# Scanning the first two units together at the start of an RWKV and MLP kernel

## The edit

GpSimd, VectorE, ScalarE and the SyncE queue get another order of the same work; no arithmetic changes. VectorE does the four scans and reciprocals of units 0 and 1 in window -2, one after the other. Unit 0's k and unit 1's w, b and a are loaded ahead of unit 0's score store. GpSimd issues the loads of the first four weight pieces in window -1 instead of -2, behind its multiplies. The two halves of the weight splits are spread over slots: ScalarE splits pieces 0 to 3 in slots 0 to 3 of window 0 (before: all four in slot 6 of window -1) and pieces 4 to 7 in slots 2 to 5 of window 1 (before: 0 to 3); VectorE does its part one slot later than before in both windows. a and b get more semaphores, so that loads of two units can be in flight.

```diff
-        a_loaded = [sem(f"a_loaded{i}") for i in range(2)]
-        b_loaded = sem("b_loaded")
+        a_loaded = [sem(f"a_loaded{i}") for i in range(4)]
+        b_loaded = [sem(f"b_loaded{i}") for i in range(2)]
...
         def pool_a(pool, n):
-            pool.wait_ge(a_loaded[c], 16 * (u + 1))
+            pool.wait_ge(a_loaded[n % 4], 16 * (u // 2 + 1))
...
         def gpsimd_program(pool):
...
-                if g == -2:
+                if g == -1:
                     pool.wait_ge(p_loaded, 32)
                     for i in range(4):
                         load_piece(pool, i)
...
         def sync_program(sp):
             load_w(sp, 0)
-            for g in range(-2, NU):
+            load_b(sp, 0)
+            load_a(sp, 0)
+            load_k(sp, 0)
+            load_w(sp, 1)
+            load_b(sp, 1)
+            load_a(sp, 1)
+            store_p(sp, 0)
+            load_p(sp, 0)
+            load_v_tok(sp, 0)
+            load_w(sp, 2)
+            store_p(sp, 1)
+            store_t(sp, 0)
+            load_t(sp, 0)
+            load_p(sp, 1)
+            load_late(sp, 0)
+            for g in range(NU):
...
         def scalar_program(act):
...
-                    elif s == 6 and g == -1:
-                        for i in range(4):
-                            split_hi(act, i)
-                    elif s < 4 and g == 1:
-                        split_hi(act, s + 4)
+                    if g == 0 and s < 4:
+                        split_hi(act, s)
+                    elif g == 1 and 2 <= s <= 5:
+                        split_hi(act, s + 2)
...
         def vector_program(dve):
...
-                    if s == 0 and later:
+                    if g == -2 and s == 0:
+                        for first in range(4):
+                            dve_decay(dve, first)
+                    elif s == 0 and later and now:
                         dve_decay(dve, n + 4)
...
-                    elif s == 4 and later:
+                    elif s == 4 and later and now:
                         dve_decay(dve, n + 5)
...
-                    if g == 0 and 1 <= s <= 4:
-                        split_lo(dve, s - 1)
-                    elif g == 1 and 2 <= s <= 5:
-                        split_lo(dve, s + 2)
+                    if g == 0 and 2 <= s <= 5:
+                        split_lo(dve, s - 2)
+                    elif g == 1 and 3 <= s <= 6:
+                        split_lo(dve, s + 1)
```

More of the change, by code:

```diff
@@ L271, in pool_b @@
             u, c = divmod(n, 2)
-            pool.wait_ge(b_loaded, 16 * (u + 1))
+            pool.wait_ge(b_loaded[u % 2], 16 * (u // 2 + 1))
             pool.wait_ge(inv_ready, n + 1)
@@ L347, in load_a @@
                     sp.dma_start(a_sb[:, n % 5].rearrange("p q t -> p (q t)"),
-                                 aF[u, :, c].rearrange("p q t -> p (q t)")).then_inc(a_loaded[c], 16)
+                                 aF[u, :, c].rearrange("p q t -> p (q t)")).then_inc(a_loaded[n % 4], 16)
         def load_b(sp, u):
@@ L354, in load_b @@
                 sp.dma_start(b_sb[:, u % 2].rearrange("p c q t -> p (c q t)"),
-                             bF[u].rearrange("p c q t -> p (c q t)")).then_inc(b_loaded, 16)
+                             bF[u].rearrange("p c q t -> p (c q t)")).then_inc(b_loaded[u % 2], 16)
         def load_k(sp, u):
@@ L477, in sync_program @@
                 store_y(sp, 2 * g + 1)
-                if g >= 1 and g % 2 == 1:
+                if g % 2 == 1:
                     load_x(sp, g // 2)
```

## What the kernel has to compute

```python
for t in range(S):                      # S = 768
    y[:, :, t] = einsum('bhd,bhde->bhe', rt, state)
    Sa = einsum('bhde,bhe->bhd', state, at)
    state = state * wt[:, :, None, :] - einsum('bhd,bhe->bhde', Sa, bt)
    state = state + einsum('bhd,bhe->bhde', vt, kt)
...
x = y.transpose(0, 2, 1, 3).reshape(3072, 320)
h = x @ w_in                            # 320 x 2048
x = maximum(0.01 * h, h) @ w_out        # 2048 x 320
gate = 1 / (1 + exp(-(x @ w_gate)))     # 320 x 1536
out = (gate * (x @ w_val)) @ w_out2     # 1536 x 320
```

## Baseline

| | |
|---|---|
| median of 3 runs | 1255.51 us |
| profiled execution | 1253.21 us, span 1251.5 us |
| TensorE busy | 1135.5 us, 91% |
| VectorE busy | 651.8 us, 52% |
| one split of an up piece on VectorE | 1.22 + 0.69 us |
| one multiply of b by the inverse on GpSimd | 1.26 us |

### Its profile

One profiled execution on the slowest core, in us unless ns is written; L12 is line 12 of the kernel. 1 busy time (PEld: TensorE's weight loads), 2 busy tenths in 40 slices (PEclk: granted clock), 3 DMA queues, 4 the chain that ended last, 5 costly groups with the idle time before them and its releaser, 6 DMA issues.

```text
span 1251.5 us, 35763 instructions
## 1 busy us (share of the span) xinstructions
PE 1135.5 (91%) x15840; PEld 982.6 (79%) x15840; DVE 651.8 (52%) x1292; ACT 386.1 (31%) x722; POOL 105.9 (8%) x99
## 2 busy tenths in 40 slices
PE   1067598999999999999999999799999999999998
PEld 1067497888788878878888888688888888888887
DVE  5868668494949484958575512244322223232322
ACT  1031223333333333333333332454322223232322
POOL 3111111010101010202020000000000000000000
PEclk9996656999999989999999999899999999999999
DMA  5344534334351524353424210423010101010000
GB/s 154 126 126 123 144 79 126 81 99 105 126 126 63 137 90 120 91 131 102 104 60 126 61 52 8 160 98 105 1 55 1 55 1 55 1 45 12 21 1 22
DMA packets 132489, 99.79 MB, mean 80 GB/s; under 512 B 96368, under 2 KB 108656, under 8 KB 132336
## 3 DMA queue, kind: packets, MB, share of 16 engines
q1 hardware_dynamic: 129888, 85.06, 24.7%
q0 software_dynamic: 2448, 12.45, 2.6%
HBM read 78.61 MB, written 18.87 MB: 78 GB/s over the span
## 4 chain that ended last, share of the span: by engine, by line
PE 48%; DVE 1%; DMA 1%; issue 1%; ACT 0%; SPq 0%; ACTq 0%; DVEq 0%
PE bank L715 21%; PE bank L664 6%; PE bank L735 3%; PE bank L733 3%; PE bank L734 3%; PE bank L679 1%; PE bank L680 1%; PE bank L681 1%; PE bank L683 1%; PE bank L684 1%; DMA x_f<-x 1%; PE bank L640 0%; PE bank L619 0%; PE bank L635 0%; PE bank L542 0%
## 5 line engine op out<-in xcount | busy, mean ns | idle before, releaser
L1093 DVE TENSOR_TENSOR g_lo<-g_full,g_hi 128x512 fp32r<-128x512 f32 x168 | 117.2, 698 | 240.2 <-ACT g_hi L870 239.9
L1145 DVE TENSOR_TENSOR g_full<-bank,h_sb 128x512 f32<-128x512 f32 x72 | 49.8, 691 | 207.4 <-PE bank L715 198.3
L664 PE MATMUL bank<-x_hi,w_up 128*128 128x512 f32 x480 | 140.2, 423 | 12.0 <-ACT x_hi L879 7.4
L870 ACT CAST g_hi<-g_full 128x512 fp32r<-128x512 f32 x168 | 104.4, 621 | 134.7 <-DVE g_full L1145 131.6
L1047 DVE TENSOR_TENSOR prod<-t_unit,p_unit 128x126 f32<-128x126 f32 (+22 forms) x372 | 116.7, 314 | 43.5 <-DMA p_unit<-p_dram 32.2
L863 ACT ACTIVATE g_full<-bank 128x512 f32<-128x512 f32 x96 | 57.5, 599 | 230.8 <-PE bank L664 227.1
L715 PE MATMUL bank<-x_hi,up 128*128 128x512 f32 x480 | 125.5, 391 | 0.0
L1051 DVE TENSOR_TENSOR t_unit<-t_unit,prod 128x126 f32<-128x126 f32 (+22 forms) x372 | 113.9, 306 | 12.8
L664 PEld LDWEIGHTS bank<-x_hi,w_up 128*128 128x128 f32 x480 | 86.5, 193 | 32.7 <-ACT x_hi L879 7.8
L715 PEld LDWEIGHTS bank<-x_hi,up 128*128 128x128 f32 x480 | 88.2, 188 | 15.8
L501 PE MATMUL bank<-a_sb,b_sb 40*64 40x64 f32 x768 | 36.9, 246 | 55.7 <-POOL a_sb L268 55.7
(11 more groups left out here) (118 smaller groups left out, 2149.4 us busy)
## 6 DMA issues: line engine op xcount, KB each, us to landing
w_raw<-in_wF SPq DMA_DIRECT2D x24, 260.0 KB, 3.4
b_sb<-in_bF SPq DMA_DIRECT2D x12, 512.0 KB, 5.8
a_sb<-in_aF SPq DMA_DIRECT2D x24, 256.0 KB, 6.0
p_unit<-p_dram SPq DMA_DIRECT2D x24, 256.0 KB, 3.9
k_sb<-in_kF SPq DMA_DIRECT2D x12, 512.0 KB, 4.6
v_sb<-in_vF SPq DMA_DIRECT2D x12, 512.0 KB, 4.7
r_sb<-in_rF SPq DMA_DIRECT2D x12, 512.0 KB, 6.8
stage<-in_w_out POOLq DMA_DIRECT2D x7, 640.0 KB, 7.3
```

The costliest lines, as they stand in the source:

```text
L664: last = nc.tensor.matmul(up_bank(m)[:], lhs, rhs, start=(e == 0), stop=(e == len(products) - 1))
L870: nc.scalar.copy(g_hi[:, m % 2], g_full[:]).then_inc(g_hi_ready, 1)
L1093: nc.vector.tensor_tensor(g_lo[:, m % 2], g_full[:], g_hi[:, m % 2].bitcast(F32), ALU.subtract).then_inc(g_lo_ready, 1)
```

## Timing with the edit

Change in run time: -1.5%.

The changed kernel takes 1234.01 us (median of 4 executions, 1232.61 to 1234.62), the kernel before 1253.43 us (median of 4, 1248.44 to 1255.85). The ratio is 0.9848, with a 95% interval of 0.9813 to 0.9884: 19.4 us less. The profiled execution took 1234.62 us, its span is 1232.9 us, 18.6 us less than before. On a second chip the changed kernel took 1238.64 us (6 executions) beside 1253.06 us for the kernel before (10), 14.4 us less; an eleventh execution of the kernel before, 1266.21 us at a lower clock, is left out of that median.

What follows compares the result with a forecast made beforehand. A chain of latencies through VectorE and the DMA queue before layer 1 was taken as the bound: 1255.5 - 17 (unit 1's score load earlier) - 2 (weight splits) = 1236.5 us, range 1228 to 1245.

Steps and rivals of the forecast that it cites:

- TensorE sets the time from layer 1 on, so the start arrives at the end: From layer 1 on: TensorE is busy throughout, so every microsecond its start moves forward should come off the end.
- The columns, 4.6 us of scan and 4.8 us of slow operations off them: Unit 0's columns on VectorE: 4.6 us of scan and about 4.8 us slowed beside GpSimd multiplies leave, ending near 45.5.
- A microsecond for the DMA that the score store shares with the early loads: Score store before the columns: sharing the DMA with the new early loads was allowed a microsecond of cost.
- The queue, 8.8 us of score store out from between the inverse's store and its load: In-order DMA queue: unit 1's score store goes out earlier, taking 8.8 us from between unit 0's inverse store and load.
- The splits one slot later, 2 us: VectorE ahead of the state update: one weight split (1.9 us) per unit leaves, worth perhaps 2 us over two units.
- Slower through the clock, 1266 us: Layer 1's start: half clock for 60 us would cost 30 us, ending near 1266; no separate chance given.

## Review

### Why the prediction was right, and what it had wrong inside

The kernel became 19.4 us faster (1253.43 to 1234.01); 19 us, to 1236.5, were predicted. On a second chip the same change brought 14.4 us (1253.06 to 1238.64), which still lies in the predicted range. The mechanism was right. That the sum met the first chip's time so closely is luck: two of its terms were too large, and other gains stood in for them.

**The main cause** is that VectorE does unit 1's two scans with their reciprocals before unit 0's scores come back, instead of one within and one behind unit 0's columns. In the changed kernel's trace the scans and reciprocals end at 22.62, and VectorE still waits 4.78 us for the scores, where it had waited 12.84. With all of the change but the weight splits, the kernel took 1236.9 and, on the second chip, 1236.7 us, 16 to 17 us less than before. With only the loads early it took 1252.2 us beside 1253.6, ratio 0.9999 (0.9977 to 1.0020). So neither the splits nor the early loads did it. What remains is the scans together with the order of GpSimd and the queue. The queue's share was measured (about 2 us, below). GpSimd's order was never changed alone; its share, about 3 us, is read from the traces.

**TensorE sets the time from layer 1 on, so the start arrives at the end: right.** Layer 1 begins 17.0 us earlier (179.38 instead of 196.40), and the profiled span is 18.6 us shorter. From that start to the end the kernel before takes 1055.1 us and the changed one 1053.5; a second trace of the changed kernel has 1056.2. The 1.6 us that the span gained beyond the start are within that spread.

**The columns, 4.6 us of scan and 4.8 us of slow operations off them: right.** They took 27.1 us and take 17.9, that is 9.2 us less, of 9.4. Holding one GpSimd multiply back so that it ran beside the columns made one operation of 0.26 us take 1.21 us, and the columns 1.0 us longer. The change has GpSimd's multiplies for unit 0, and those of unit 1's a and b, done at 25.17, before the columns begin. But 3.0 us of the 4.8 are not the scans' doing. They were one operation of 3.27 us (0.24 without GpSimd) beside the multiplies of unit 0's k, which in the kernel before came behind GpSimd's weight loads and now run before the columns. That operation starts at 29.20 and the first multiply's row only at 29.87, so the rows don't explain all of its length. Unit 1's k multiplies still fall beside unit 1's columns in the changed kernel (from 66.91), with those of unit 2's b and a: four operations of 0.26 us take 4.70 us there, 3.7 us that are still to be had.

**A microsecond for the DMA that the score store shares with the early loads: the right size, the wrong cause.** Unit 0's columns begin 0.93 us later. With the early loads alone they began at 27.11, no later than in the kernel before. What is late is GpSimd: its multiply of b at 13.78 takes 2.01 us beside the third scan (13.55) instead of 1.26, and ScalarE moves the second half of unit 0's scores at 19.07 instead of 18.33.

**The queue, 8.8 us of score store out from between the inverse's store and its load: too large, and the wrong cause.** The whole row was taken off. But the inverse's load has to wait for its store to land: in the changed kernel it is issued 5.0 us after the store (46.16 to 51.13), in the kernel before 10.3 us (56.41 to 66.69), so 5.3 us came there and not 8.8. Another 2.0 us came that the prediction doesn't have: in the kernel before the inverse's store stood behind the load of unit 2's w, which went out at 55.56 as the second scan ended. From the end of unit 0's columns to the start of unit 1's it took 20.2 us before and takes 13.1, so 7.1 us came in all. Unit 1's score load went out at 54.51 and not near 53: 15.5 us earlier instead of 17.

With unit 1's store put back behind the inverse's store, and the scans left early, unit 1's columns began only 1.8 us later, and 2.1 us later in a second pair of traces. The kernel took 1238.6 us, and on the second chip 1239.4, 0.8 us more than the change beside it. The store had held the queue for 8.84 us in the kernel before because half of its scores weren't there: in that trace ScalarE moves the second half of unit 1's scores at 63.60, as the second scan begins only at 54.30. With the scores ready the same eight stores issue in 5.02 us, mostly while the queue waits for the inverse's store to land. So some 5 of the 7.1 us belong to the second scan, and about 2 to the queue's order.

**The splits one slot later, 2 us: not shown.** Moved alone, they gave 1251.0 us beside 1253.8, ratio 0.9985 (0.9959 to 1.0012). Put back in the changed kernel, they gave 1236.7 us beside 1238.6 for the change, the wrong way round. The step that isn't borne out is that time off VectorE "ahead of the state update" arrives. With the splits moved alone, window 0's first y product comes 2.5 us earlier, 0.95 us of which were there before the splits. But the second half of the window isn't set by VectorE alone: it takes 13.3 us when the clock granted to TensorE is 1.00, 16.7 at 0.67 and 19.4 at 0.50, the last with the splits in either place. With two splits taken out of window 0 altogether, on top of a faster variant, the kernel took 1229.9 us, against 1228.8 without (on another chip, and at a higher clock in window 0).

**What filled in.** Unit 1's columns begin 15.3 us earlier, layer 1 17.0 us, the median is 19.4 us lower. The way from unit 1's columns to layer 1 took 121.8 us before and 120.2 in the changed kernel. In a second trace of the changed kernel it took 121.9 us, and with the store put back 117.2. The last microseconds are of the size of that spread.

**Slower through the clock, 1266 us: did not happen.** The clock averaged 0.84 in 180 to 200 us and 1.00 from 200 on, so layer 1 got its full clock as soon after its start as before. Between 80 and 180 us it was low in both kernels: 0.53 to 0.59 in the changed one, 0.59 to 0.73 in the one before, and the second half of window 0 took 17.9 us instead of 16.5. The longer executions of one kernel mostly have the lower mean clock: on the second chip the change took 1233.98 us at a mean clock of 0.952 and 1242.46 at 0.946. Not always: with the splits put back, 1234.26 us came at 0.955 and 1241.54 at 0.954.

**What was left on the table.** The wait that the change uncovered, 7.20 us of VectorE for unit 1's scores, was nearly all removed by swapping two loads in the queue: with the score load ahead of the inverse's load layer 1 began 5.3 us earlier, and the kernel took 1228.8 us, 5.2 less than the change (on another chip). Doing so in every window gave 1233.2 us where the change, on the same chip, took 1238.6.

### What to carry to other kernels

When an in-order queue seems to hold something up, look whether its long item is long because it waits for its own data. A queue row of 8.84 us was 5.02 us of issue once the data were there, and the gain belonged to whoever made the data late. Put small dependent VectorE operations where GpSimd doesn't multiply, and put a load whose data are ready into the gap in which the queue waits for a store to land. Ask of every row taken off a path what waited beneath it: here the landing of another store, which left 5.3 us of 8.8. Don't count on a term of 1 or 2 us in a stretch where TensorE idles and its clock varies: one kernel's executions here lay 8 us apart, and one such stretch took 13.3 us in one trace and 16.7 in another.

### What the runs showed of the hardware

The granted clock of one stretch of the same kernel was 1.00 in one execution and 0.67 in another, and the stretch took 13.3 and 16.7 us. In the trace of the variant that loads unit 1's scores ahead of the inverse, the clock goes from 1.00 (60 to 65 us) to 0.50 (70 to 75, where TensorE is idle) and stays there for 75 to 90 us, although TensorE is counted busy for 13.1 of those 15 us with matmuls of 40 to 64 columns. An idle stretch isn't always a low one: in the kernel before the clock reads 1.00 over 20 to 40 us, in which TensorE ran nothing. The Trainium skill, "TensorE: Matmul & The Clock Gate", section "What's actually happening", knows two levels only, 1.2 and 2.4 GHz. The traces agree as far as they go: no row here is below 0.50 or above 1.00, so values between them can be read as means over a stretch. In the trace with added matmuls the clock was at 1.00 for 15 us, and not through the next idle stretch. Whether the added matmuls brought it up isn't shown, as a kernel without them had 1.00 for 13.3 us.

VectorE's operations behave differently beside a GpSimd multiply. The small multiplies and adds of the columns wait for it (0.26 to 1.21 us). The reciprocal doesn't: it takes 3.35 us with multiplies beside it as without. Where the scan started first (13.55, the multiply at 13.78) the scan kept its 1.18 us, and the multiply took 2.01 us instead of 1.26.
